# Routing the last attention batch: three tiles choose their experts together, and GpSimd writes their one-hot rows

## What was changed

In the last batch the first three tiles (`TOGETHER = C - 2`) keep their logits and are chosen together in chunk 3 and ranked together in chunk 4; the fourth tile is chosen right behind that, the fifth as before. The one-hot rows of the three are written by GpSimd, which waits for `rows_ready`, and TensorE's `place` waits for `placed_late` for them. The five placings of the third batch, all in chunk 1 before, are spread over chunks 1 (two), 2 (one) and 4 (two, behind the masks of the short chunk). The low part of unit 6 moves from the last chunk to a place behind the slots and starts, and the idle matmuls there are nine instead of twelve.

```diff
+    TOGETHER = C - 2
...
@@ GpSimd @@
+            pool.wait_ge(rows_ready, 1)
+            for c in range(TOGETHER):
+                r, t = ROWS[c], (B - 1) * C + c
+                nc.gpsimd.tensor_scalar(in_row[0:r, t, :], row[0:r, :], rows[0:r, c:c + 1], None, ALU.is_equal)
+                nc.gpsimd.tensor_scalar(in_slot[0:r, t, :], slot_no[0:r, :], slots_of[0:r, c:c + 1],
+                                        token[0:r, t:t + 1], ALU.is_equal, ALU.mult).then_inc(placed_late, 1)
             for c in range(C):
                 pool.wait_ge(x_stored[c], 16 * B + 16)
...
-            def choose(b, c, start):
+            def choose(t, r, steps):
+                step = lambda ins: step_of(B * STEPS_B - 1, steps, ins)
+                dve.wait_ge(logged, t + 1)
                 lg = plog[0:r, 0:E]
                 nc.vector.tensor_reduce(top1[0:r, :], lg, X, ALU.max)
...
+                step(nc.vector.tensor_copy(logits[0:r, t, :], plog[0:r, 0:2 * E]))
                 step(nc.vector.scalar_tensor_tensor(out=cand[0:r, :], in0=lg, scalar=top1[0:r, :], in1=rev[0:r, :],
                                                     op0=ALU.is_ge, op1=ALU.mult))
+                if r < P:
+                    nc.vector.memset(hot_now[r:P, :], 0.0)
                 step(nc.vector.tensor_reduce(pick1[0:r, :], cand[0:r, :], X, ALU.max))
                 nc.vector.tensor_scalar(hot_now[0:r, :], cand[0:r, :], pick1[0:r, :], None,
                                         ALU.is_equal).then_inc(hot_ready, 1)
...
@@ VectorE, batch(b, first, last), chunk c @@
                     if c == 0 and not first:
                         keep_logits(*after(b, 0, -1))
                         steps = [0]
-                        choose_batch(b - 1, steps)
+                        choose_batch(b - 1, C, steps)
                     if c == 1 and not first:
-                        place_batch(b - 1, steps)
-                    if c >= 1 and last:
-                        choose(b, c - 1, c == 1)
-                    elif c >= 1:
+                        place_batch(b - 1, C, steps)
+                    if c >= 1 and not (last and c > TOGETHER):
                         keep_logits(b, c - 1)
-                    if c == 1 and last:
-                        for i in range(C):
+                    if last and c == TOGETHER:
+                        last_steps = [0]
+                        choose_batch(b, TOGETHER, last_steps)
+
+                    if c >= 1 and not first and not (last and c == TOGETHER):
+                        for i in range(C)[0 if c == 1 else c - 1 if last and c > TOGETHER else c:c + 1]:
                             place_tile(b - 1, i)
-                    elif c >= 1 and not first and not last:
-                        for i in range(C)[0 if c == 1 else c:c + 1]:
-                            place_tile(b - 1, i)
-
-                    unit = first_units(b, c - 1, first, last)
+
+                    unit = None if last and c == TOGETHER else first_units(b, c - 1 if not (last and c > TOGETHER) else c - 2, first, last)
                     if unit:
                         first_low(*unit)
+                    if last and c == TOGETHER + 1:
+                        place_batch(b, TOGETHER, last_steps)
+                        choose(NT - 2, ROWS[-2], singles)
+                        keep_hot(NT - 2, ROWS[-2])
...
             nc.vector.tensor_copy(starts[:, 0:E + 1], st_f[0:1, :]).then_inc(starts_ready, 1)
+
+            first_low(UE - 2, UE - 2)
...
@@ TensorE @@
-                if isinstance(b, int) and b == B - 1 and c > 0:
-                    pe.wait_ge(hot_ready, B - 1 + c)
-                    rank()
-                elif n > 0:
+                if n > 0:
                     pe.wait_ge(logits_kept, b * C + c)
                     if c == 0 and not (isinstance(b, int) and b == 0):
                         pe.wait_ge(hot_ready, b)
-                        rank_batch()
+                        rank_batch(C)
+                    if c == TOGETHER and isinstance(b, int) and b == B - 1:
+                        pe.wait_ge(hot_ready, B)
+                        rank_batch(TOGETHER)
...
             def place(t):
                 r = ROWS[t % C]
-                pe.wait_ge(placed, t + 1)
+                if t < (B - 1) * C:
+                    pe.wait_ge(placed, t + 1)
+                elif t % C < TOGETHER:
+                    pe.wait_ge(placed_late, t % C + 1)
+                else:
+                    pe.wait_ge(placed, t + 1 - TOGETHER)
...
-            keep_busy(12, pscore[0][:].rearrange("p j t -> p (j t)"))
+            keep_busy(9, pscore[0][:].rearrange("p j t -> p (j t)"))
```

More of the change, by code:

```diff
@@ L269, in retention_moe_bilinear @@
         rank_read = sem("rank_read")
+        rows_ready = sem("rows_ready")
+        placed_late = sem("placed_late")
         placed = sem("placed")
@@ L821, in scale_qk @@
                     nc.vector.tensor_tensor(heads, heads, power, ALU.mult).then_inc(scaled, 1)
-            STEPS = 4
+            singles = [0]
             HALF = (R - 1) / 2.0
@@ L850, in step_of, with over_experts @@
                 dve.wait_ge(tile_step, base + steps[0])
-            def over_experts(m):
-                return m[:].unsqueeze(2).broadcast_to([P, C, E])
+            def over_experts(m, n):
+                return m[:, 0:n].unsqueeze(2).broadcast_to([P, n, E])
             def keep_logits(b, c):
@@ L861, in keep_logits, with choose_batch @@
                                       plog[0:r, 0:2 * E].unsqueeze(1)).then_inc(logits_kept, 1)
-            def choose_batch(b, steps):
+            def choose_batch(b, n, steps):
                 step = lambda ins: step_of(b * STEPS_B, steps, ins)
[L866 to L874, removed]
+                dve.wait_ge(logits_kept, b * C + n)
+                lg = logits[:, bass.ds(b * C, n), 0:E]
+                found = cands[:, 0:n, :]
+                step(nc.vector.tensor_reduce(tops[:, 0:n], lg, X, ALU.max))
+                step(nc.vector.tensor_tensor(found, lg, over_experts(tops, n), ALU.is_ge))
+                step(nc.vector.tensor_tensor(found, found, rev[:].unsqueeze(1).broadcast_to([P, n, E]), ALU.mult))
+                step(nc.vector.tensor_reduce(picks[:, 0:n], found, X, ALU.max))
+                nc.vector.tensor_tensor(hot[:, bass.ds(b * C, n), :], found, over_experts(picks, n), ALU.is_equal)
+                r = ROWS[n - 1]
@@ L875, in choose_batch @@
                 if r < P:
-                    nc.vector.tensor_tensor(hots[0:r, C - 1, :], cands[0:r, C - 1, :], picks[0:r, C - 1:C].broadcast_to([r, E]), ALU.is_equal)
-                n = C if r == P else C - 1
-                nc.vector.tensor_tensor(hots[:, 0:n, :], cands[:, 0:n, :], picks[:, 0:n].unsqueeze(2).broadcast_to([P, n, E]),
+                    n -= 1
+                    nc.vector.tensor_tensor(hots[0:r, n, :], cands[0:r, n, :], picks[0:r, n:n + 1].broadcast_to([r, E]), ALU.is_equal)
@@ L879, in choose_batch, with place_batch @@
+                nc.vector.tensor_tensor(hots[:, 0:n, :], cands[:, 0:n, :], over_experts(picks, n),
                                         ALU.is_equal).then_inc(hot_ready, 1)
-            def place_batch(b, steps):
+            def place_batch(b, n, steps):
                 step = lambda ins: step_of(b * STEPS_B, steps, ins)
[L884 to L887, removed]
+                dve.wait_ge(logged, b * C + (n + 1))
+                step(nc.vector.scalar_tensor_tensor(out=ranks_x[:, 0:n, :], in0=plog[:, 2 * E:(2 + n) * E].rearrange("p (c e) -> p c e", e=E),
+                                                    scalar=-HALF, in1=hots[:, 0:n, :], op0=ALU.add, op1=ALU.mult))
+                step(nc.vector.tensor_reduce(hots_sum[:], hots[:, 0:n, :].rearrange("p c e -> p e c"), X, ALU.add))
@@ L888, in place_batch @@
                 nc.vector.tensor_tensor(hot_sum[:], hot_sum[:], hots_sum[:], ALU.add)
[L889 to L892, removed]
+                step(nc.vector.tensor_reduce(ranks[:, 0:n], ranks_x[:, 0:n, :], X, ALU.add))
@@ L893, in place_batch @@
+                step(nc.vector.tensor_scalar(blks[:, 0:n], ranks[:, 0:n], 1.0 / R, SHIFT, ALU.mult, ALU.add))
+                step(nc.vector.tensor_scalar(blks[:, 0:n], blks[:, 0:n], SHIFT, None, ALU.subtract))
+                nc.vector.scalar_tensor_tensor(out=slots_of[:, 0:n], in0=picks[:, 0:n], scalar=-float(NB), in1=blks[:, 0:n],
                                                op0=ALU.mult, op1=ALU.add)
-                step(nc.vector.scalar_tensor_tensor(out=rows[:], in0=blks[:], scalar=-float(R), in1=ranks[:],
-                                                    op0=ALU.mult, op1=ALU.add))
+                ins = nc.vector.scalar_tensor_tensor(out=rows[:, 0:n], in0=blks[:, 0:n], scalar=-float(R), in1=ranks[:, 0:n],
+                                                     op0=ALU.mult, op1=ALU.add)
@@ L898, in place_tile @@
+                if n == C:
+                    step(ins)
+                else:
```

(40 more changed lines are left out.)

## What the kernel has to compute

```python
# retention attention: B=4, H=8, S=576, head dim 64
ret = scale * (q @ k.T) * (gamma_h ** (i - j) for j <= i, else 0)
x = (ret @ v) as (2304 tokens, 512)
# 8 experts, each token goes to one: argmax over its 8 logits
logits = x @ w_gate;  e = argmax(logits)
y[t] = softmax(logits)[t, e] * sigmoid(x @ w_output_gate)[t, e] * (relu(x @ w1[e]) @ w2[e])
# bilinear layer
out = ((y @ w_a) * (y @ w_b)) @ w_out        # d_ff = 1536
```

## Where the time went without the edit

| | |
|---|---|
| Median of three runs | 845.9 us (845.89 to 846.08) |
| The profiled execution: its own time, its span | 845.52 us, 843.8 us |
| TensorE, VectorE, ScalarE, GpSimd busy | 823.6, 328.2, 264.3, 113.4 us |
| Last batch's chunk 1, VectorE: joint ranking of the batch before | 97.32 to 98.79 us (1.47) |
| then the choice of one tile | 98.81 to 100.05 us (1.24) |
| then five tiles' one-hot rows | 100.07 to 102.13 us (2.06) |
| One weight unit's low part on the chain of waits | 1.13 us |
| The choice of the last tile, read of the maximum to one-hot | 119.35 to 120.38 us |
| Joint ranking on TensorE (first two pieces of three) | 0.12 and 0.09 us |
| Last slots matmul, slots read out, starts written | 123.67, 123.76, 124.83 us |
| First expert matmul | 132.15 us |

### One profiled run, no edit

How to read it: one execution, slowest core, us unless ns; L and a number is a source line. 1 busy time by engine, 2 the same in 40 slices (tenths; PEclk the granted TensorE clock), 3 DMA queues, 4 the chain that set the end, 5 groups by cost and what they waited for, 6 DMA issues and landing times.

```text
span 843.8 us, 15016 instructions
## 1 busy us (share of the span) xinstructions
PE 823.6 (98%) x5566; PEld 769.2 (91%) x5567; DVE 328.2 (39%) x647; ACT 264.3 (31%) x487; POOL 113.4 (13%) x159
## 2 busy tenths in 40 slices
PE   8999979999999999999999999999999999999995
PEld 6888858999999999999999999999999999999994
DVE  5577885455455464463442211211221221221111
ACT  3566543354354354352332111111111111111111
POOL 2000002101101101140502300500140041002001
PEclk9999989999999999999999999999999999999998
DMA  9989817257357348458201100110010010001001
GB/s 188 221 219 230 216 35 248 85 201 257 83 188 264 84 180 264 112 190 288 71 1 38 38 0 1 40 37 1 25 50 0 0 37 0 0 1 38 1 0 38
DMA packets 93145, 83.76 MB, mean 99 GB/s; under 512 B 61085, under 2 KB 73919, under 8 KB 93103
## 3 DMA queue, kind: packets, MB, share of 16 engines
q1 hardware_dynamic: 88591, 71.45, 28.4%
q0 software_dynamic: 4368, 11.71, 4.8%
q10 hardware_dynamic: 144, 0.04, 0.0%
HBM read 68.16 MB, written 15.04 MB: 99 GB/s over the span
## 4 chain that ended last, share of the span: by engine, by line
PE 95%; DVE 3%; DMA 1%; issue 1%; SPq 0%; ACT 0%; POOLq 0%; POOL 0%; DVEq 0%
PE pa L1471 18%; PE pb L1471 18%; PE po L1491 18%; PE py L1422 14%; PE pu L1411 9%; PE pu L1393 4%; PE pscore L1197 2%; PE pout L1246 2%; PE pu L1401 2%; PE pout L1221 1%; PE px L1370 1%; PE pstate L1233 1%; PE px_tok L1208 1%; PE pq L1185 1%; PE pk L1185 1%; PE pscore L1276 1%
## 5 line engine op out<-in xcount | busy, mean ns | idle before, releaser
L1143 DVE TENSOR_TENSOR g_sb<-pb,a_sb 128x384 f32<-128x384 f32 x72 | 40.2, 558 | 291.2 <-PE pb L1471 261.1
L1471 PE MATMUL pb<-x_hi,w_hi 128*128 128x384 f32 x288 | 96.9, 336 | 0.0
L1471 PE MATMUL pb<-x_lo,w_hi 128*128 128x384 f32 x288 | 96.9, 336 | 0.0
L1471 PE MATMUL pb<-x_hi,w_lo 128*128 128x384 f32 x288 | 96.8, 336 | 0.0
L778 ACT COPY a_sb<-pa 128x384 f32<-128x384 f32 x72 | 34.7, 481 | 195.6 <-PE pa L1471 195.6
L785 ACT CAST g_hi<-g_sb 128x384 fp32r<-128x384 f32 x72 | 36.9, 513 | 162.4 <-DVE g_sb L1143 157.7
L1422 PE MATMUL py<-h_hi,w_hi 128*128 128x336 f32 x256 | 83.7, 327 | 0.0
L1102 DVE TENSOR_TENSOR w_lo<-land,w_hi 128x1024 fp32r<-128x1024 f32 x64 | 79.2, 1238 | 10.2 <-ACT w_hi L734 10.1
L1471 PE MATMUL pa<-x_hi,w_hi 128*128 128x384 f32 x240 | 81.4, 339 | 0.0
L1471 PE MATMUL pa<-x_hi,w_lo 128*128 128x384 f32 x240 | 81.1, 338 | 0.0
L1422 PE MATMUL py<-h_hi,w_lo 128*128 128x336 f32 x256 | 81.0, 316 | 0.0
(11 more groups left out here) (247 smaller groups left out, 1602.8 us busy)
## 6 DMA issues: line engine op xcount, KB each, us to landing
land<-in_moe_w_dram SPq DMA_DIRECT2D x64, 512.0 KB, 8.8
y_columns<-y_out SPq DMA_DIRECT2D x8, 672.0 KB, 6.6
q_in<-in_q_dram SPq DMA_DIRECT2D x16, 256.0 KB, 4.1
k_in<-in_k_dram SPq DMA_DIRECT2D x16, 256.0 KB, 4.7
v_in<-in_v_dram SPq DMA_DIRECT2D x16, 256.0 KB, 4.8
x_tokens<-x_tok SPq DMA_DIRECT2D x16, 256.0 KB, 2.8
y_in<-y_columns SPq DMA_DIRECT2D x5, 768.0 KB, 4.4
land<-in_moe_w_b_dram SPq DMA_DIRECT2D x6, 512.0 KB, 10.1
```

The costliest lines, as they stand in the source:

```text
L1143: nc.vector.tensor_tensor(g_sb[:], pb[f % 2][:, 0:GT], a_sb[:], ALU.mult).then_inc(prod_done, 1)
L1471: ins = nc.tensor.matmul(acc[:, 0:GT], w[:, cols(d)], x2[:, d, :], start=(d == 0 and n == 0), stop=(d == DC - 1 and n == 2))
```

## Forecast, written ahead of the run

TensorE's waits for VectorE's routing were taken to set window 0's start, whose shift is the whole change: 2.6 us from the earlier rank read, masks included, plus 0.4 us from the clock, giving 842.9 us, range 841.5 to 844.3.

## On the chip

The edit hardly moved the run time (-0.39%).

The changed kernel takes 842.53 us (median of six runs, 842.02 to 843.83) against 845.89 us (six runs, 845.32 to 847.06): ratio 0.9961, 95% interval 0.9949 to 0.9974. The forecast was 842.9 us with a range of 841.5 to 844.3.

What follows compares the result with a forecast made beforehand.

Steps and rivals of the forecast that it cites:

- VectorE's chain behind the last mask: Routing work after the last mask, near 111.0 us: fourth tile's rank read near 116.0 instead of 118.6, 2.6 us in all.
- A shift of the first expert matmul: Window 0 starts at about 132 us; TensorE is never idle afterwards, so that start's shift is the whole change.
- Mask waits: TensorE's waits in the last batch (1.13, 0.22, 0.72 us) go, less 0.12 for the joint ranking: about 1.95 us.
- What was said to remove the waits: In chunk 1 VectorE loses one single-tile choice (1.24 us) and three of five placings (1.2 us); masks come by 100.4 us.
- The clock: With shorter waits TensorE's granted clock stays high longer or returns earlier: up to 1.4 us in transposes and placings, 0.4 counted.
- GpSimd's rows: Six rows on GpSimd take an estimated 2.6 us, ready near 117.2 when TensorE wants them near 120: off the path.
- The forecast's bad case: GpSimd's comparisons take 1.5 us each instead of 0.4; last row near 123.6, kernel about 847 us; slower given 0.03.
- Fewer idle matmuls: Three fewer idle matmuls bring at most 0.2 us, as the third gather, issued at 127.61, lands about 3.6 us later.
- The low part behind the slots: It delays only VectorE's end of routing, by 1.13 us, where over 1.1 us is spare.

## Review

### Why the prediction was right in its sum, and which steps missed

**Outright.** The kernel became 3.4 us faster (845.89 to 842.53 us) because VectorE's queue in the last attention batch holds less work ahead of what TensorE waits for. Choosing three tiles together instead of one by one took away TensorE's three waits for masks (1.13, 0.22 and 0.72 us) and the single rankings. Moving one weight unit's low part behind the slots and three tiles' one-hot rows to GpSimd shortened VectorE's chain behind the last mask. The last tile's logits came 3.13 us earlier, measured from the scores of chunk 2 in both traces, and the first expert matmul 3.09 us earlier. A further 0.38 us between the two traces arises in their first 13 us, in code that did not change; whether the medians hold some of it is open.

**A shift of the first expert matmul is the whole change in time: right.** From that matmul to the end of the span it was 711.7 us before and 711.6 after, without idle time on TensorE in either trace.

**The shares.** With the joint choice alone (unit 6's low part in its old place, rows on VectorE, all five placings of the third batch in chunk 1, nine idle matmuls) the last logits came 1.88 us earlier and the kernel took 843.95 us. Either the low part or the rows put back alone into the changed kernel cost 1.02 us there (843.83 and 843.92 us). Put back together with the two late placings (about 0.8 us of VectorE's time) returned to chunk 1, they cost 1.25 us: 1.02 + 1.02 - 0.8 = 1.24. So up to the last logits each piece of VectorE's queue behind the last mask counts almost one for one. Behind them either piece put back alone cost another 0.55 us by the read-out of the slots: the granted clock fell between 113 and 115 us instead of near 117, and the first six placings took 1.27 us instead of 0.81. The low part moved alone in the old kernel gave 1.16 us at the last logits, and 844.77 us.

**Mask waits, forecast 1.95 us: right in mechanism, too small.** The logit parts of the fourth tile moved from 113.94 to 111.17 us, which is 2.39 us when the 0.38 us are taken off by which the traces already differ. The waits removed are 2.07 us. The other 0.3 us the forecast left out: the single rankings on TensorE in chunks 2 and 3 went as well (about 0.07 us each, start to start), and the rest, under 0.1 us in each chunk, is not traced to a cause. The joint ranking, for which 0.12 us were taken off, comes behind these logit parts.

**What was said to remove the waits: half right.** The forecast counted both the dropped single choice (1.24 us) and three fewer placings in chunk 1 (1.2 us) for it. With all five placings in chunk 1 and the joint choice kept, TensorE still had no wait for a mask (the mask was done 0.15 us before TensorE came to it). The spread was not needed. Not named in the forecast: the low part of unit 3 moved as well, from ahead of the last mask to behind it. There it takes 1.25 us of the chain to the fourth tile's rank. No run puts it back, so how far the wait of 0.72 us went by the joint choice and how far by this move is not shown.

**VectorE's chain behind the last mask, forecast 2.6 us in all: it was 3.13.** The masks were done 0.2 us earlier than forecast. The joint ranking took 1.27 us (112.42 to 113.69) where the forecast took 1.47 from the five-tile form, and from the fourth tile's one-hot to the read of its rank it was 0.3 us where 0.55 was taken. The low part took 1.25 us where 1.13 was taken.

**The clock, forecast a gain of 0.4 us: wrong, it was nothing.** TensorE's granted clock fell from 1.00 (2.4 GHz) to 0.50 (1.2 GHz) at about 117 us instead of 116, behind short waits (TensorE was busy for 0.52 us of the two from 113 to 115 us), and it stayed at 0.50 to 127 us. The old kernel's was back by 123 us, and at 0.50 again from 126 to between 129 and 130 us, so each was at half clock for about 10 us. From the last logits to the read-out of the slots TensorE needed 5.04 us against 4.95. Its transposes (0.63 against 1.06 us) and first six placings (0.81 against 1.27) were faster, but behind the latter it waited 0.24 us for the last tile's choice; the next thirteen placings (2.43 against 2.08) and the one behind them were slower.

This compares one trace with one trace, and executions of the kernel before differ by more than that: with a mean granted clock of 0.991 over the span they took 844.7 to 845.7 us, with 0.988 they took 845.8 to 847.4, and its trace has 0.991 (845.52 us). So a few tenths of a microsecond in the clock's part stay open.

With four idle matmuls in the wait for the fourth tile's choice the granted clock stayed at 1.00 from 110 to 131 us, TensorE was busy for 1.37 us of the two from 113 to 115 us, and the slots came 0.69 us earlier. The Trainium skill ("TensorE: Matmul & The Clock Gate", section "What's actually happening") has it that the throttled state is the default, and activity releases it. These two kernels agree with that. So the gain that the forecast hoped for exists, but shorter waits elsewhere did not bring it; what was needed was work inside the wait that remained.

**Luck in the sum.** The forecast gain of 3.0 us stands against 3.09 in the traces because two errors, 0.5 us too little for VectorE's queue and 0.4 too much for the clock, nearly cancel.

**GpSimd's rows, forecast 2.6 us and off the path: off the path, but 4.55 us.** A tile's two rows cost GpSimd 1.5 us and VectorE 0.4. The rate of the subtraction with two full inputs (2.96 ns a column, at 384 columns) did not carry over to comparisons with per-row scalars at 128 and 168 columns, which took 4.8 to 5.5 ns a column; how much of that is a fixed cost of each instruction no run separates. The last row was ready at 118.43 us, and TensorE began to load it at 118.93: the spare time was 0.5 us, not the nearly 3 us forecast. With one full input and per-row scalars GpSimd took 3.8 times as long as VectorE. The Trainium skill ("GPSIMD Engine Reference", section "4.1 Engine selection") puts elementwise work with one input roughly at line rate on GpSimd. These rows do not agree, and the measurement decides. The forecast's bad case, 1.5 us for each instruction, did not come: they took 0.61 and 0.92 us.

**Fewer idle matmuls, forecast at most 0.2 us: right by the medians.** With twelve again the kernel took 842.43 us against 842.53, though in the trace the first expert matmul came 0.3 us later.

**The low part behind the slots delays nothing: right.** From the read-out of the slots to the first expert matmul it was 8.39 us before and 8.34 after. VectorE's spare time is used up, though: before, it stood idle 1.25 us ahead of its first `x_lo`; after, the eighth low part ended when the first `x_hi` was ready (128.54 us), and `x_lo` began at 128.57 us without idle time. The last `x_lo` was written at 130.32 us, and TensorE reads the first from 132.48.

### What to carry to other kernels

In a tail of short dependent steps, list what one engine's queue holds between the event that everyone waits for and the step before it; what nobody needs yet (a weight's low part, rows that are read microseconds later) costs its full length there. It can stand behind the hand-over, or on an idle engine even at four times its price as long as it is done in time (here with 0.5 us to spare). Pieces may overlap another wait: put them back alone and together before naming shares. Here they added up (1.02 + 1.02 - 0.8 against 1.25 us). If TensorE will still wait, a few idle matmuls inside that wait can be worth more than those behind it: four inside brought 0.69 us, twelve instead of nine behind brought nothing.

### What the runs showed of the hardware

- In the changed kernel TensorE's clock fell at about 117 us though the waits marked ahead of it were all short (0.47, 0.96, 0.35 and 0.24 us). Where idle matmuls filled most of the longest (0.81 us in the trace), it did not fall.
- Nine idle matmuls from 122.66 us in the changed kernel had all ended (126.66 us) when the clock came back at 127 us; in the kernel with twelve from 122.84 us it was back within them, near 127 us too, and in the old one within the twelve from 126.07 us, between 129 and 130 us. How many run at half clock is not the same from one kernel to the next.
- GpSimd's comparison of a 128-column row with a per-row scalar took 0.61 us, and that of 168 columns with a second multiplication 0.92 us, where VectorE starts the next instruction after 0.16 and 0.24 us.
